# Mixers: input transposes first in a phase, one group of scores behind the channel mixer's turn, the token mixer's share last in the mixed outputs

## The chip, the cores and the metric

One core of a Trainium2 chip runs the whole program. The metric is the device time in microseconds (us) of one execution, given as a median over several executions. The engines of the core are called as in the profile: PE is TensorE's matmul, PEld its weight load, DVE is VectorE, ACT is ScalarE, POOL is GpSimd, SP is SyncE, which here issues all DMAs.

## What is computed

Three stages follow each other. A recurrence over 768 positions in 8 heads of width 40 gives `x` of shape (4, 768, 320). Then comes an attention layer with four experts, of which each position keeps two, and then a mixer over positions and one over channels:

```python
def _moe_ref(x, w_gate, wq, wk, wv, wo):      # x: (4, 768, 320), E = 4 experts, Hd = 64
    logits = x @ w_gate                        # top 2 of 4, softmax over the two
    for e in range(E):
        q, k, v = x @ wq[e], x @ wk[e], x @ wv[e]
        scores = scale * (q @ k.transpose(0, 2, 1))     # causal, softmax over k
        ye = a @ v @ wo[e]
        out += mask * w * ye

def _moe2_ref(x, w_tok1, w_tok2, w_ch1, w_ch2):
    xt = x.transpose(0, 2, 1)
    h = np.maximum(xt @ w_tok1, 0.0) @ w_tok2
    u = x + h.transpose(0, 2, 1)
    h2 = np.maximum(u @ w_ch1, 0.0) @ w_ch2
    return u + h2
```

## The kernel before

The program is one block for the recurrence (until about 580 us of the span) and one block, `mixers`, for the rest. The change touches `mixers` alone.

**Phases.** `mixers` runs five phases, p = 0 to 4. In phase p the attention of batch entry a = p and the channel mixer of entry m = p − 1 are interleaved; phase 0 has attention alone and phase 4 the channel mixer alone. A phase has 33 steps j, and attention unit n = j − 5 is treated in step j. Each engine runs the same nested loop over p and j by a hand-written order (PE from L1292, ACT from L1387, DVE from L1545), and the list `fills` (L908) repeats that order to number the products, so that semaphore counts come out of it. Every engine is strictly in order, so an instruction that waits holds up all behind it on that engine.

**Names used below.**
- x(h,i): three transposes of the input into one bank (`turn_x`, L1138), half h = 0, 1, columns i = 0 to 2; drained by ACT (L1343) and then DVE (L1465, L1468) into `xts`. Steps 0 (h = 0) and 1 (h = 1).
- q or k(pair,h): 8 matmuls for queries or keys of a pair of experts (`qk`, L1147), drained by ACT (L1351) and DVE (L1477); for keys in phases 1 to 3 POOL copies a half (L1111). q(0,0) in step 1, k(0,0) in step 2, k(0,1) in step 3, k(1,0) in step 15, q(1,1) in step 17. Each needs the last x of its half drained.
- s(n): the scores of unit n (`scores`, L1166, matmuls of L1186 to L1189). From phase 1 on there is one score area, so s(n) waits until s(n − 1) is drained: a maximum by DVE (L1512), its scaling (L1513), an exponential by ACT (L1368) with a read of its sum. s(12), the first of the second pair, also needs q(1,0) and k(1,0).
- c(i) and y(i): the channel mixer's turns, c(i) 16 matmuls into a bank (`channels_in`, L1252), drained by ACT (L1375) and DVE (L1531); y(i) 12 matmuls into `ybank` (`channels_out`, L1267). `mlp_turns` spreads 18 of each over the steps of a phase: c(0) in step 0, none in step 1, c(1) in step 2, y(0) in step 3, y(7) and c(9) in step 16.
- t(n), o(k), bk(k): transposes of the probabilities (L1197), product with the values (L1212), and its transpose back (L1219).
- h(0), h(1): the token mixer's hidden products in the last step (`tokens_hidden`), drained by ACT into `hn` (L1432, L1433). Then, after the steps, u(h,i): six mixed outputs (`mixed`, L1243), each with 6 matmuls from `wo` and `ots` and 4 from `hn` and `wt2`, drained by ACT (L1437) and DVE (L1538, L1541).

**The banks.** All products but s and y go to a ring of four banks (`begin`, L1131): the product with number r waits until the one with number r − 4 is drained. `freed` waits for a product's drains, `until` leaves out a wait that has been met before. c(0) waits besides for u(0,2).

All matmuls made by `product` have the line L1051, so their rows are told apart by their operands: `bank<-xts,wo` and `bank<-wt,hn` are u, `bank<-us,wc` is c, `ybank<-wc,h` is y, `bank<-xts,wqkv` is q and k.

Of the kernel before, what the change touches and what calls it, by code (L numbers as in the profile page):

```python
# [16 lines left out]
B, H, S, D = 4, 8, 768, 40  # L17
# [805 lines left out]
HALF = S // 2  # L823
# [6 lines left out]
def mixers(nc, sems, shared, x_dram, wqkvg_d, wo_d, wt1_d, wt2_d, wc1_d, wc2_d, consts, out):  # L830
# [3 lines left out]
    NU = NBLK * NE  # L834
    PAIRU = 2 * NBLK
# [14 lines left out]
    def x_fills(j):  # L850

        return [(j, i) for i in range(3)] if j < 2 else []
# [22 lines left out]
    def mlp_turns(j):  # L875
# [9 lines left out]
        done = [max(turns_till(i) for i in range(k + 1)) for k in (j, j + 1)]  # L885
        return range(done[0], done[1])

    def late_turn(n):

        u = (n - PAIRU) // 2 - 2  # L890
        return u if n % 2 == 0 and 0 <= u < NBLK else None
# [16 lines left out]
    fills = []  # L908
    for p in range(B + 1):
        a, m = p, p - 1  # L910
        for j in range(NSTEP):
            n = j - ATT
            if a < B and 0 <= n + 1 < NU:
                fills.append(("s", a, n + 1))
            if a < B:
                fills += [("qk", a, x, pair, h) for x, pair, h in qk_fills(j)]
            if m >= 0:
                for x in mlp_turns(j):
                    if x % 2 == 0 and x // 2 < PIECES:
                        fills.append(("c", m, x // 2))  # L920
                    if x % 2 and x // 2 % PPC == 0 and x // 2 > 0:
                        fills.append(("y", m, x // 2 // PPC - 1))
            if a < B:
                fills += [("x", a, h, i) for h, i in x_fills(j)]
                if late_turn(n) is not None:
                    fills.append(("ot", a, late_turn(n)))
                fills += [("v", a, w) for w in v_fills(j)]
                if out_pair(n) is not None:
                    fills.append(("o", a, out_pair(n)))
                if back_pair(n) is not None:  # L930
                    fills.append(("bk", a, back_pair(n)))
                if 0 <= n < NU:
                    fills += [("t", a, n, i) for i in range(len(t_parts(n)))]
                fills += [("G", a, k) for k in tokens_in_turns(a, n)]
                if j == NSTEP - 1:
                    fills += [("h", a, k) for k in range(2)]
        if a < B:
            fills += [("u", a, h, i) for h in range(2) for i in range(3)]
# [18 lines left out]
    with ExitStack() as ctx:  # L957
# [21 lines left out]
        hn = sb("hn", [P, 2, DX])  # L979
# [69 lines left out]
        def product(o, pairs, first=True, last=True):  # L1049
            for n, (l, rr) in enumerate(pairs):  # L1050
                m = nc.tensor.matmul(o, l, rr, start=first and n == 0, stop=last and n == len(pairs) - 1)  # L1051
            return m
# [62 lines left out]
        def _(pe):  # L1115
# [9 lines left out]
            def freed(s):  # L1125
                if s in v_pos:
                    until(free_v, v_pos[s] + 1)
                if s in a_pos:
                    until(free_a, a_pos[s] + 1)
# [112 lines left out]

            def mixed(a, h, i):  # L1243
                o = begin(("u", a, h, i))
                freed(("h", a, 1))
                freed(("ot", a, NBLK - 1))
                cs, ts = slice(i * P, (i + 1) * P), slice(h * HALF, (h + 1) * HALF)
                pairs = [p for k in range(2) for p in hi_lo(lambda n: wo[:, n, k, cs], lambda n: ots[:, 2 * n + k, ts])]
                pairs += [(hn[:, k, cs], wt2[:, k, ts]) for k in range(2)]
                product(o[:, 0:HALF], pairs).then_inc(full, 1)  # L1250

            def channels_in(m, i):  # L1252
                c, q = i // PPC, i % PPC
# [38 lines left out]
            for p in range(B + 1):  # L1292
                a, m = p, p - 1
                for j in range(NSTEP):
                    n = j - ATT
                    if a < B and 0 <= n + 1 < NU:
                        scores(a, n + 1)
                    if a < B:
                        for x, pair, h in qk_fills(j):
                            qk(a, x, pair, h)  # L1300
                    if m >= 0:
                        for x in mlp_turns(j):
                            if x % 2 == 0 and x // 2 < PIECES:
                                channels_in(m, x // 2)
                            if x % 2 and x // 2 > 0:
                                channels_out(m, x // 2 - 1)
                    if a < B:
                        if late_turn(n) is not None:
                            turn_attended(a, late_turn(n))
                        for h, i in x_fills(j):  # L1310
                            turn_x(a, h, i)
                        for w in v_fills(j):
                            values(a, w)
                        if out_pair(n) is not None:
                            attend(a, out_pair(n))
                        if back_pair(n) is not None:
                            turn_back(a, back_pair(n))
                        if 0 <= n < NU:
                            turn_probs(a, n)
                        for k in tokens_in_turns(a, n):  # L1320
                            tokens_in(a, k)
                        if j == NSTEP - 1:
                            for k in range(2):
                                tokens_hidden(a, k)
                if a < B:
                    for h in range(2):
                        for i in range(3):
                            mixed(a, h, i)

        @block.scalar  # L1330
        def _(act):
# [55 lines left out]
            for p in range(B + 1):  # L1387
                a, m = p, p - 1
                for j in range(NSTEP):
                    n = j - ATT  # L1390
                    if p == 0 and j == 0:
# [2 lines left out]
                        cp(negb[:, :], on[:, 4, 0:P], ACT.Copy).then_inc(cast, 1)  # L1394
                        cp(identb[:, :], ident[:, :], ACT.Copy).then_inc(cast, 1)
                        cp(eyes[:, :], on[:, 0:3, :].rearrange("p a b -> p (a b)")[:, 0:DM + 2 * P], ACT.Copy).then_inc(cast, 1)
                    if a < B and 0 <= n + 1 < NU:
                        exps(a, n + 1)
                    if a < B:
                        for x, pair, h in qk_fills(j):  # L1400
# [1 line left out]
                    if m >= 0:  # L1402
                        for x in mlp_turns(j):
                            if x % 2 == 0 and x // 2 < PIECES:
                                channels_in(m, x // 2)
                            if x % 2 and x // 2 % PPC == 0 and x // 2 > 0:
                                channels_out(m, x // 2 // PPC - 1)
                    if a < B:
                        if late_turn(n) is not None:
                            u = late_turn(n)  # L1410
                            o = drain(("ot", a, u))[:, 0:2 * P].rearrange("p (k t) -> p k t", k=2)
                            cp(ots[:, 0:2, u * P:(u + 1) * P], o, ACT.Copy).then_inc(free_a, 1)
                        for h, i in x_fills(j):
                            turn_x(a, h, i)
                        for w in v_fills(j):
                            values(a, w)
                        if n == 2:
                            gates(a)
                        if out_pair(n) is not None:
                            k = out_pair(n)  # L1420
                            cp(oraw[:, k % 2, :], drain(("o", a, k))[:, 0:P], ACT.Copy).then_inc(free_a, 1)
                        if 0 <= n < NU:
                            for i, (j0, j1) in enumerate(t_parts(n)):
                                if t_by_act(("t", a, n, i)):
                                    cp(probt[:, n % 2, j0 * P:j1 * P], drain(("t", a, n, i))[:, 0:(j1 - j0) * P], ACT.Copy)\
                                        .then_inc(free_a, 1)
                        for k in tokens_in_turns(a, n):
                            cp(gt[:, 0, k, :], drain(("G", a, k))[:, 0:DTOK], ACT.Copy).then_inc(free_a, 1)
                        if j == NSTEP - 1:
                            for k in range(2):  # L1430
                                o = drain(("h", a, k))
                                cp(hn[:, k, 0:DM], o[:, 0:DM], ACT.Relu)  # L1432
                                cp(hn[:, k, DM:DX], o[:, 2 * P:DM], ACT.Relu).then_inc(free_a, 1)  # L1433
# [6 lines left out]
        def _(dve):  # L1440
# [104 lines left out]
            for p in range(B + 1):  # L1545
                a, m = p, p - 1
                for j in range(NSTEP):
                    n = j - ATT
                    if a < B and 0 <= n + 1 < NU:
                        maxes(a, n + 1)  # L1550
                    if a < B:
                        for x, pair, h in qk_fills(j):
# [1 line left out]
                    if m >= 0:  # L1554
                        for x in mlp_turns(j):
                            if x % 2 == 0 and x // 2 < PIECES:
                                channels_in(m, x // 2)
                    if a < B:
                        if late_turn(n) is not None:
                            u = late_turn(n)  # L1560
                            ts = slice(u * P, (u + 1) * P)
                            o = drain(("ot", a, u))[:, 0:2 * P].rearrange("p (k t) -> p k t", k=2)
                            v.tensor_tensor(ots[:, 2:4, ts], o, f(ots[:, 0:2, ts]), ALU.subtract).then_inc(free_v, 1)
                        for h, i in x_fills(j):
                            turn_x(a, h, i)
                        if n in (1, 2, 3):
                            gates(a, n - 1)
                        if back_pair(n) is not None:
# [106 lines left out]
```

## Time and profile before

| | us |
|---|---|
| median of 3 runs | 1246.15 (1245.8 to 1246.78) |
| profiled execution, its own time | 1243.43 |
| its span | 1241.6 |
| PE busy, of the span | 1131.3 (91%) |
| PEld busy | 979.7 (79%) |
| DVE, ACT, POOL busy | 645.8, 471.3, 341.8 |

The recurrence takes the first 580 us. The four phases with attention end at about 695, 853, 1010 and 1169 us, and phase 4 runs to the end. The profiled execution lies 2.7 us below the median of the timed runs; its span is 1.8 us shorter than its own time.

To read it: the timeline of a stretch gives one line for each run of like instructions, with their start, their time, engine, line, output and inputs, count, and in square brackets the idle time of the engine ahead of them with what ended it. Matmul ends are modelled. PEclk is the granted clock of TensorE, where 1.0 is 2.4 GHz and 0.5 is 1.2 GHz.

### The profile page before, as it was taken

How to read it: one execution, taken by the hardware profiler on the slowest of the kernel's cores; microseconds unless marked ns; L12 is line 12 of the kernel's file. 1: busy time of each engine (PE TensorE's matmuls, PEld its weight loads, DVE VectorE, ACT ScalarE, POOL GpSimd, SP SyncE). 2: the span in 40 equal slices, each digit the busy share in tenths (PEclk: the TensorE clock that was granted, in tenths of full speed). 3: DMA queues.
4: the chain of work that ended last, by engine and by line, in shares of the span. 5: the costliest groups of instructions: out<-in, count | busy, mean ns of one | idle time of the engine just before them, and what ended most of it. 6: DMA issues, size and time to landing. Idle time of an engine off the chain costs nothing.

```text
span 1241.6 us, 29701 instructions
## 1 busy us (share of the span) xinstructions
PE 1131.3 (91%) x11950; PEld 979.7 (79%) x11950; DVE 645.8 (52%) x1756; ACT 471.3 (38%) x1380; POOL 341.8 (28%) x576
## 2 busy tenths in 40 slices
PE   2189999999999999996877999998999999999998
PEld 1167888888888888884766798997989979889898
DVE  8966666667665554553664344433455434454111
ACT  6143444444444332323554334333344333443211
POOL 6248648459386282100360000000000000000000
PEclk9989999999999999997889999999999999999999
DMA  8454363453643512222231000001000010000000
GB/s 191 135 137 109 85 175 84 117 147 84 161 111 83 132 50 79 55 83 61 73 120 39 1 1 12 12 2 49 1 11 12 1 50 1 11 12 1 12 12 22
DMA packets 101117, 78.65 MB, mean 63 GB/s; under 512 B 68109, under 2 KB 92677, under 8 KB 100981
## 3 DMA queue, kind: packets, MB, share of 16 engines
q1 hardware_dynamic: 100980, 76.76, 23.2%
q8 instruction: 95, 1.56, 0.5%
q14 instruction: 42, 0.34, 0.1%
HBM read 62.58 MB, written 14.16 MB: 62 GB/s over the span
## 4 chain that ended last, share of the span: by engine, by line
PE 43%; DVE 5%; ACT 4%; issue 1%; DMA 0%; SPq 0%; ACTq 0%; DVEq 0%
PE bank L1051 23%; PE ybank L1051 10%; PE bank L1212 3%; PE bank L1197 2%; DVE mx L1512 2%; PE sbank L1186 1%; ACT probs L1368 1%; PE sbank L1187 1%; PE ybank L1288 1%; DVE h L1531 1%; ACT h L1375 1%; DVE on L1525 1%; ACT qks L1351 1%; PE bank L1225 1%; PE sbank L1189 0%
## 5 line engine op out<-in xcount | busy, mean ns | idle before, releaser
L1051 PE MATMUL bank<-us,wc 128*128 128x256 f32 x1152 | 151.6, 284 | 0.0
L1051 PE MATMUL ybank<-wc,h 128*128 128x320 f32 x864 | 144.5, 314 | 0.0
L1051 PEld LDWEIGHTS bank<-us,wc 128*128 128x128 f32 x1152 | 142.8, 189 | 1.6 <-issue 0.5
L1531 DVE SCALAR_TENSOR_TENSOR h<-bank,h 128x512 fp32r<-128x512 f32 x72 | 49.8, 691 | 179.3 <-ACT h L1375 179.3
L1111 POOL CAST qks<-qks 64x384 fp32r<-64x384 f32 x24 | 12.1, 503 | 443.6 <-ACT qks L1351 443.1
L1051 PEld LDWEIGHTS ybank<-wc,h 128*128 128x128 f32 x864 | 129.0, 189 | 0.2
L1368 ACT ACTIVATE probs<-sbank,nm 128x128 f32<-128x128 f32 (+5 forms) x84 | 53.3, 635 | 127.5 <-DVE nm L1513 127.5
L746 DVE SCALAR_TENSOR_TENSOR stt<-cbank,total,bd 120x120 f32<-120x120 f32 (+1 forms) x198 | 67.0, 339 | 58.0 <-PE cbank L516 47.8
L387 POOL TENSOR_TENSOR invs<-invs,outer 128x31 f32<-128x31 f32 (+15 forms) x155 | 85.9, 554 | 12.1
L382 POOL TENSOR_TENSOR outer<-mats,invs 128x31 f32<-128x31 f32 (+15 forms) x155 | 80.5, 519 | 19.0 <-DMA invs<-in_eye 9.6
L348 POOL TENSOR_TENSOR amask<-pack,hm 120x384 f32<-120x384 f32 (+1 forms) x66 | 54.5, 827 | 110.8 <-PE rot L459 110.6
L1375 ACT ACTIVATE h<-bank 128x512 fp32r<-128x512 f32 x72 | 43.0, 597 | 107.5 <-PE bank L1051 105.8
L516 PE MATMUL cbank<-stt,phi 120*120 120x120 f32 (+1 forms) x374 | 79.3, 294 | 1.6 <-DVE stt L746 1.2
L807 DVE TENSOR_TENSOR ystage<-rot,scalet 128x120 f32<-128x120 f32 (+1 forms) x66 | 18.4, 279 | 107.2 <-PE rot L575 107.2
L359 POOL TENSOR_TENSOR pack<-pack,suffix 120x256 f32<-120x256 f32 (+1 forms) x66 | 47.1, 713 | 97.6 <-DVE scale L735 71.4
L1051 PE MATMUL bank<-xts,wqkv 128*128 128x384 f32 x256 | 56.7, 366 | 16.1 <-DVE xts L1468 12.5
L648 ACT ACTIVATE alv<-rot 128x120 f32<-128x120 f32 (+1 forms) x66 | 17.6, 266 | 137.2 <-PE rot L442 137.2
L431 PE MATMUL rot<-amaskn,pack 120*32 120x96 f32 (+1 forms) x528 | 25.4, 282 | 43.7 <-DVE rvmat L706 19.7
L638 ACT ACTIVATE amaskn<-pack,hm 120x128 f32<-120x128 f32 x192 | 61.8, 391 | 8.7 <-POOL pack L361 8.7
L516 PEld LDWEIGHTS cbank<-stt,phi 120*120 120x120 f32 (+1 forms) x374 | 53.0, 181 | 13.1 <-DVE stt L746 6.7
L1051 PEld LDWEIGHTS bank<-xts,wqkv 128*128 128x128 f32 x256 | 47.1, 203 | 19.2 <-DVE xts L1468 14.0
L1512 DVE TENSOR_REDUCE mx<-sbank 128x1 f32<-128x128 f32 (+5 forms) x84 | 52.0, 619 | 19.1 <-PE sbank L1189 18.3
(155 smaller groups left out, 2669.8 us busy)
## 6 DMA issues: line engine op xcount, KB each, us to landing
pack<-in_em SPq DMA_DIRECT2D x17, 720.0 KB, 6.5
rmask<-in_rz SPq DMA_DIRECT2D x60, 180.0 KB, 2.6
pack<-in_em SPq DMA_DIRECT2D x60, 120.0 KB, 2.2
decay<-in_wz SPq DMA_DIRECT2D x17, 255.0 KB, 4.3
vtok<-in_vn SPq DMA_DIRECT2D x6, 640.0 KB, 5.5
probs<-x_scratch SPq DMA_DIRECT2D x4, 960.0 KB, 5.4
out<-yst SPq DMA_DIRECT2D x24, 160.0 KB, 1.9
x_scratch<-ystage SPq DMA_DIRECT2D x60, 60.0 KB, 1.6
```

Of the source, the lines that this page charges most:

```text
L348: return nc.gpsimd.tensor_tensor(dst, src.unsqueeze(1).to_broadcast([R, nh, P]), hm[0:R, 0:nh].unsqueeze(2).to_broadcast([R, nh, P]), ALU. ...
L359: nc.gpsimd.tensor_tensor(kx, kx, suf.unsqueeze(1).to_broadcast([R, 2, CPB, C]), ALU.mult)
L382: nc.gpsimd.tensor_tensor(prod, mats[:, 0:t, t:t + 1].to_broadcast([P, t, w]), invs[:, t:t + 1, t:C].to_broadcast([P, t, w]), ALU.mult).th ...
L387: nc.gpsimd.tensor_tensor(tgt, tgt, prod, ALU.subtract).then_inc(inv_step, 1)
L516: mm(cbank[0:R, c, P:P + R], phi[0:R, s % 2, c, 0:R], state(s, c), start=False, stop=True, skip_group_check=True).then_inc(chain_full, 1)
L638: last = cp(amaskn[0:R, f % PF, j, :], pack1[0:R, f // PER % P1, f % PER, AVEC, :], ACT.Copy, scale=hm[0:R, j:j + 1])
L746: v.scalar_tensor_tensor(state(s, c + 1), cbank[0:R, c, P:P + R], total[0:R, to, g, (c + 1) % CPB:(c + 1) % CPB + 1], bd[0:R, 0:R], ALU.mu ...
L1051: m = nc.tensor.matmul(o, l, rr, start=first and n == 0, stop=last and n == len(pairs) - 1)
L1368: cp(prob[:, n % 2, 0:w], score_bank(a, n)[:, 0:w], ACT.Exp, bias=nm[:, n % 2, :], scale=SCORE_SCALE, accum_out=sums[:, n % 8:n % 8 + 1]). ...
L1375: cp(h2[:, i % 3, 0, :, :], o, ACT.Relu).then_inc(free_a, 1)
L1512: then(v.reduce_max(mx[:, n % 2, :], score_bank(a, n)[:, 0:w], AX.X))
L1531: v.scalar_tensor_tensor(h2[:, i % 3, 1, :, :], o, 0.0, f(h2[:, i % 3, 0, :, :]), ALU.max, ALU.subtract)\
```

## The change

Three moves, in the list `fills` and in the loops of PE, ACT and DVE alike; no instruction is added or removed.

1. x(h,i) goes to the head of its step. In step 0 of phases 1 to 3 the transposes now stand ahead of c(0), which stood ahead of them. In step 1 of phases 0 to 3 they stand ahead of q(0,0), which stood ahead of them. The ring's numbers move along: its order was u(0,0) to u(1,2), c(0), x(0,0) to x(0,2), q(0,0), x(1,0) to x(1,2), k(0,0), c(1); it is now u(0,0) to u(1,2), x(0,0) to x(0,2), c(0), x(1,0) to x(1,2), q(0,0), k(0,0), c(1).
2. s(12) goes behind y(7) and c(9) in step 16. Phase 0 has no such turns, so its order stays.
3. In each u(h,i) the wait for h(1)'s drain goes behind the 6 matmuls from `wo` and `ots`, ahead of the 4 from `hn`.

```diff
+    def scores_late(n):
+
+        return n == PAIRU
+
...
             n = j - ATT
-            if a < B and 0 <= n + 1 < NU:
+            if a < B:
+                fills += [("x", a, h, i) for h, i in x_fills(j)]
+            if a < B and 0 <= n + 1 < NU and not scores_late(n + 1):
                 fills.append(("s", a, n + 1))
             if a < B:
                 fills += [("qk", a, x, pair, h) for x, pair, h in qk_fills(j)]
...
             if a < B:
-                fills += [("x", a, h, i) for h, i in x_fills(j)]
+                if 0 <= n + 1 < NU and scores_late(n + 1):
+                    fills.append(("s", a, n + 1))
                 if late_turn(n) is not None:
                     fills.append(("ot", a, late_turn(n)))
...
             def mixed(a, h, i):
                 o = begin(("u", a, h, i))
-                freed(("h", a, 1))
                 freed(("ot", a, NBLK - 1))
                 cs, ts = slice(i * P, (i + 1) * P), slice(h * HALF, (h + 1) * HALF)
                 pairs = [p for k in range(2) for p in hi_lo(lambda n: wo[:, n, k, cs], lambda n: ots[:, 2 * n + k, ts])]
-                pairs += [(hn[:, k, cs], wt2[:, k, ts]) for k in range(2)]
-                product(o[:, 0:HALF], pairs).then_inc(full, 1)
+                product(o[:, 0:HALF], pairs, last=False)
+                freed(("h", a, 1))
+                product(o[:, 0:HALF], [(hn[:, k, cs], wt2[:, k, ts]) for k in range(2)], first=False).then_inc(full, 1)
...
                 a, m = p, p - 1
                 for j in range(NSTEP):
                     n = j - ATT
-                    if a < B and 0 <= n + 1 < NU:
+                    if a < B:
+                        for h, i in x_fills(j):
+                            turn_x(a, h, i)
+                    if a < B and 0 <= n + 1 < NU and not scores_late(n + 1):
                         scores(a, n + 1)
...
                     if a < B:
+                        if 0 <= n + 1 < NU and scores_late(n + 1):
+                            scores(a, n + 1)
                         if late_turn(n) is not None:
                             turn_attended(a, late_turn(n))
-                        for h, i in x_fills(j):
-                            turn_x(a, h, i)
                         for w in v_fills(j):
                             values(a, w)
```

The loops of ACT and DVE are changed in the same way as PE's, with `exps` and `maxes` in the place of `scores`.

## Rows read from the trace of the kernel before

**Rows 1.** Busy time by stretch: length, then PE, PEld, DVE, ACT, POOL, PEclk, DMA.
```profile
800.00:900.00 100.00, 95.02 (x695) 86.65 (x693) 39.42 (x99) 35.05 (x87) 2.01 (x4) 1.00 0.06 20
```

**Rows 2.** PEld's waits, 700 to 1242 us: total, times, longest.
```profile
PEld bank L1051 <- DVE xts L1468: 7.1, 3, 2.4
...
PEld sbank L1186 <- DVE qks L1477: 4.8, 3, 1.6
...
PEld bank L1051 <- ACT hn L1433: 2.7, 3, 0.9
```

**Rows 3.** Timeline, 838 to 882 us: the end of phase 1 and head of phase 2.
```profile
852.63 2.16 PEld L1051 LDWEIGHTS bank<-us,wc 128*128 128x128 f32 x16
...
853.67 0.56 DVE L1541 TENSOR_TENSOR us<-bank,us 64x384 fp32r<-64x384 f32 x1 [1.78 <-ACT us L1437]
854.74 1.01 PEld L1144 LDWEIGHTS bank<-ident,probs 128*128 128x128 f32 x9
...
855.66 0.69 DVE L1531 SCALAR_TENSOR_TENSOR h<-bank,h 128x512 fp32r<-128x512 f32 x1 [1.43 <-ACT h L1375]
856.27 1.01 DVE L1465 TENSOR_TENSOR xts<-bank,xts 128x384 fp32r<-128x384 f32 x2
857.32 0.56 DVE L1468 TENSOR_TENSOR xts<-bank,xts 64x384 fp32r<-64x384 f32 x1
858.10 1.35 PEld L1051 LDWEIGHTS bank<-xts,wqkv 128*128 128x128 f32 x8 [2.36 <-DVE xts L1468]
...
861.51 1.34 PEld L1051 LDWEIGHTS bank<-xts,wqkv 128*128 128x128 f32 x8 [0.99 <-DVE qks L1477]
...
862.84 2.00 PEld L1051 LDWEIGHTS bank<-us,wc 128*128 128x128 f32 x16
```

**Rows 4.** DMA issues of the page: the load of the next input.
```profile
probs<-x_scratch SPq DMA_DIRECT2D x4, 960.0 KB, 5.4
```

**Rows 5.** Timeline, 572 to 625 us: the head of phase 0.
```profile
589.42 2.42 PEld L1051 LDWEIGHTS bank<-xts,wqkv 128*128 128x128 f32 x8 [6.47 <-DVE xts L1468]
591.83 2.00 PEld L1144 LDWEIGHTS bank<-ident,probs 128*128 128x128 f32 x9
...
594.08 1.36 PEld L1051 LDWEIGHTS bank<-xts,wqkv 128*128 128x128 f32 x8 [0.25 <-DVE qks L1477]
```

**Rows 6.** Timeline, 896 to 935 us: steps 16 and 17 of phase 2.
```profile
921.48 0.64 PEld L1197 LDWEIGHTS bank<-ident,probs 128*128 128x128 f32 x6 [0.17 <-issue]
...
923.71 0.19 PEld L1186 LDWEIGHTS sbank<-qks 128*128 128x128 f32 x1 [1.60 <-DVE qks L1477]
...
924.33 0.29 DVE L1512 TENSOR_REDUCE mx<-sbank 128x1 f32<-128x128 f32 x1
...
925.10 0.19 ACT L1368 ACTIVATION_READ_ACCUMULATOR probs<-sbank,nm 128x1 f32 x1
925.80 1.98 PEld L1051 LDWEIGHTS bank<-us,wc 128*128 128x128 f32 x16
...
928.48 0.19 PEld L1186 LDWEIGHTS sbank<-qks 128*128 128x128 f32 x1
...
928.65 0.69 DVE L1531 SCALAR_TENSOR_TENSOR h<-bank,h 128x512 fp32r<-128x512 f32 x1 [3.85 <-ACT h L1375]
...
929.39 1.34 PEld L1051 LDWEIGHTS bank<-xts,wqkv 128*128 128x128 f32 x8 [0.47 <-DVE h L1531]
```

**Rows 7.** Timeline, 827 to 840 us: h(1), its drain and u(0,0).
```profile
836.14 1.80 PEld L1051 LDWEIGHTS bank<-wo,gt 128*128 128x128 f32 x12
...
838.58 0.22 ACT L1433 ACTIVATE hn<-bank 128x64 f32<-128x64 f32 x1
838.85 1.00 PEld L1051 LDWEIGHTS bank<-xts,wo 128*128 128x128 f32 x6 [0.91 <-ACT hn L1433]
838.85 1.32 PE L1051 MATMUL bank<-xts,wo 128*128 128x384 f32 x6 [0.64 <-ACT hn L1433]
```

**Rows 8.** Busy time by stretch, 1016 to 1020 us: the head of phase 3.
```profile
1016.00:1020.00 4.00, 4.00 (x19) 3.75 (x18) 2.20 (x5) 2.27 (x5) 0.00 (x0) 0.62 0.02 4
```

More of the change, by code:

```diff
@@ L1396, in _ @@
                         cp(eyes[:, :], on[:, 0:3, :].rearrange("p a b -> p (a b)")[:, 0:DM + 2 * P], ACT.Copy).then_inc(cast, 1)
-                    if a < B and 0 <= n + 1 < NU:
+                    if a < B:
+                        for h, i in x_fills(j):
+                            turn_x(a, h, i)
+                    if a < B and 0 <= n + 1 < NU and not scores_late(n + 1):
                         exps(a, n + 1)
@@ L1408, in _ @@
                     if a < B:
+                        if 0 <= n + 1 < NU and scores_late(n + 1):
+                            exps(a, n + 1)
                         if late_turn(n) is not None:
@@ L1412, in _ @@
                             cp(ots[:, 0:2, u * P:(u + 1) * P], o, ACT.Copy).then_inc(free_a, 1)
-                        for h, i in x_fills(j):
-                            turn_x(a, h, i)
                         for w in v_fills(j):
@@ L1548, in _ @@
                     n = j - ATT
-                    if a < B and 0 <= n + 1 < NU:
+                    if a < B:
+                        for h, i in x_fills(j):
+                            turn_x(a, h, i)
+                    if a < B and 0 <= n + 1 < NU and not scores_late(n + 1):
                         maxes(a, n + 1)
@@ L1558, in _ @@
                     if a < B:
+                        if 0 <= n + 1 < NU and scores_late(n + 1):
+                            maxes(a, n + 1)
                         if late_turn(n) is not None:
@@ L1563, in _ @@
                             v.tensor_tensor(ots[:, 2:4, ts], o, f(ots[:, 0:2, ts]), ALU.subtract).then_inc(free_v, 1)
-                        for h, i in x_fills(j):
-                            turn_x(a, h, i)
                         if n in (1, 2, 3):
```

## Prediction

> **What bounds the kernel now.** The engine shares come first. In a stretch of an inner phase PE is busy 95.0 of 100 us and DVE and ACT under 40 [rows 1], so the mixers are one long in-order queue of TensorE and only its gaps can be won; the chain of work that ended last passes through DVE and ACT only in such gaps. The table of PEld's waits then says which gaps there are, and the timeline where each stands. I measure a gap on PEld: weight loads lie back to back where nothing waits, so a later start of a group is a later end of the phase. Of the waits in phases 1 to 3 three kinds concern this change at once [rows 2]: q(0,0) for the drain of x(0,2) (3 times, 7.1 us), u(0,0) for `hn` (2.7 us here, and once more at the end of phase 0) and s(12) for the split of k(1,0) (3 times, 4.8 us). Two more stand right behind these in the timeline: k(0,0) waits 0.99 us for q(0,0)'s drain [rows 3], and q(1,1) 0.47 us for c(9)'s [rows 6]. As they repeat in each phase alike, I work each out once, in phase 2.
>
> **Move 1, phases 1 to 3.** No work goes; only the order does. Before, from the last weight load of u(1,2) at 852.63: c(0), 9 transposes, gap 2.36, q(0,0) at 858.10, 9 transposes, gap 0.99, k(0,0) at 861.51, c(1) at 862.84 [rows 3]. The gaps sum to 3.35. Now the new order by the same durations, in the same clock:
> - x(0,0) to x(0,2) from 852.63. Their ring partners are u(0,2), u(1,0) and u(1,1), drained by then, the last one 2.3 us before u(1,2). The 9 loads take 1.01: to 853.64.
> - c(0) now takes the bank of u(1,2), which DVE leaves at 853.67 + 0.56 = 854.23. It starts at about 854.3: a **new wait of 0.66**. It takes 854.74 − 852.63 = 2.11: to 856.4.
> - DVE drains x(0,i) meanwhile, from 854.23, in 1.01 + 0.04 + 0.56 = 1.61: done at 855.85, so the transposes' drains are hidden behind c(0). That is the point of the move.
> - x(1,0) to x(1,2): 856.4 to 857.4; partners x(0,0) to x(0,2), drained.
> - q(0,0) now has c(0) as ring partner. From the first weight load of c(0) to the end of DVE's L1531 it took 856.35 − 852.63 = 3.72, so that bank is free at 854.3 + 3.72 = 858.0: a **second new wait of 0.6**. q(0,0) runs from 858.0 to 859.4.
> - k(0,0) has x(1,0) as partner. DVE has it behind c(0)'s drain: 858.0 + 0.5 = 858.5, in time. The 0.99 is gone. k(0,0) ends at 860.7, and c(1) (partner x(1,1), about 859.0) starts there.
>
> c(1) starts at 860.7 in place of 862.84. Gaps of 3.35 became 1.25, so **2.1 us a phase, 6.3 us in three**. Neither new wait is in the trace. They could be nothing if DVE came earlier (3.35 a phase, 10 in all), or each as long as the old one of its place (nothing won); I take the worked value, as every term in it is a row, and allow 1.3 to 3.0 a phase. What gets worse: c(0)'s ring partner is now the product immediately ahead of the transposes, and DVE has x(0,i) ahead of c(0)'s drain, but that queue is empty by then. The transposes also move 2.1 us towards the load of the next input; SP has issued it by the end of h(1), it lands 5.4 us after its issue [rows 4], and between h(1) and the transposes lie the six u, 852.63 − 838.85 = 13.8 us, so nothing waits. No other queue is passed: SP and POOL have no step of their own between, and POOL's copy of k(0,0) only comes earlier.
>
> **Move 1, phase 0.** There is no c here. q(0,0) starts at 589.42, behind 6.47 us of idle PE, for the drain of x(0,2); behind it 9 transposes of 2.00 at the lower clock and a gap of 0.25 stand ahead of k(0,0), which runs from 594.08 to 595.44 [rows 5]. Now the second set of transposes fits in the 6.47 (its banks come free while x(0,i) is drained, at most 0.1 of it sticks out), and k(0,0) starts at about 591.9. It is 2.2 earlier but begins at the lower clock, where 8 loads took 2.42 in place of 1.36; with most of it slow it ends at 594.2, 1.2 earlier than before. k(0,1) waits besides for x(1,2), which is now drained long before, so a little more comes back there. ACT then has four copies of a key product to do, about 2 us each, and sets the pace of the next steps, so I take **1.5 us**, between 0 (ACT's queue is full anyhow) and 2.3 (all of 2.00 + 0.25). The rest of phase 0 is a chain of scores, maximum, exponential and transposes that hangs on this start, so it carries.
>
> **Move 2.** Before: the weights of t(10) end at 921.48 + 0.64 = 922.12, s(12) waits 1.60 until 923.71, y(7) follows 0.35 later, c(9) at 925.80, then bk(4) and t(11), s(13) at 928.48, and q(1,1) at 929.39 after 0.47 for c(9)'s drain [rows 6]. So s(12) costs 0.35, y(7) 1.74, and c(9), bk(4) and t(11) together 2.68. Now: y(7) at 922.12, c(9) at 923.86 (its partner k(1,0) is drained by 923.7, which is what s(12) used to wait for), s(12) at 925.8 without a wait, s(13) could start at 923.86 + 2.68 + 0.35 = 926.9. But it waits for the drain of s(12), and **DVE now has c(9) ahead of that maximum**: c(9)'s drain ends 929.34 − 925.80 = 3.54 after its first load, at 927.40; from the start of the maximum to the end of ACT's sum read it was 925.29 − 924.33 = 0.96, so s(13) starts at about 928.45. The wait of 1.60 has become one of 1.55 at s(13). Behind it q(1,1) finds c(9) drained long ago: it starts 0.44 after s(13), at 928.9 in place of 929.39. **0.5 us a phase, 1.5 in three.** If s(13) waited for nothing the move would bring 1.60 + 0.47 = 2.07 a phase, 6.2 in all; if DVE or ACT were 0.5 later than worked out, nothing. I take the worked value. Queued behind PE's wait at s(13) are q(1,1) and o(5), and ACT and DVE idle until they come; no one else waits. In phase 0 the order of step 16 is unchanged.
>
> **Move 3.** h(1)'s weights end at 836.14 + 1.80 = 837.94, and u(0,0) starts at 838.85, when ACT's L1433 has ended at 838.80 [rows 7]. The 6 matmuls that now stand ahead need 1.00 of loads, 837.94 to 838.94, and by then `hn` is there; their own needs (`ots`, and the bank of the last late transpose) were met 5 us before. So 0.91 at each of four phase ends: **3.6 us**. It could be 0.64 each by the idle time of the matmul row, 2.6 in all. First the row: PE's gap is 0.64 and PEld's 0.91 for the same wait. The Trainium skill, Perfetto Trace Analysis, Per-engine timelines, says that the profiler computes a matmul's end from its size and does not observe it; by this rule the starts are to be believed and the 0.64 is short of the true idle time, and the sum is 3.6 rather than 2.6. I go by the starts in any case, since the weight loads move by that much. u(0,0) to u(1,2) then follow at their old pitch.
>
> **The sum.** 6.3 + 1.5 + 1.5 + 3.6 = 12.9 us. Against the profiled execution's own 1243.43 that is 1230.5; against the median of the runs, which is what is predicted, 1246.15 − 12.9 = **1233.2 us**. The 2.7 us between the two belong to what differs between executions, and I carry them along unchanged.
>
> **Rivals.**
> - *The clock at a phase head.* In phase 3 the granted clock is 0.62 in the mean of 1016 to 1020 us [rows 8], so part of it at 1.2 GHz, right behind the gap of 2.4 us ahead of q(0,0). In phases 1 and 2 the same gap has no such fall. A mean of 0.62 over 4 us is 3 us at 0.5; with 8 loads of 2.42 there for 1.36 [rows 3, 5] that is at most 3 × 0.44 = 1.3 us, of which the 0.99 ahead of k(0,0) hides a part: I take 0.8. With gaps of 0.66 and 0.6 it may not fall, and the likewise lower clock of phase 0 may rise a little earlier: 1 to 2 us more, some 1231.7. The Trainium skill, TensorE: Matmul & The Clock Gate, What's actually happening, says that the clock is low unless activity keeps it up; by that rule the shorter gaps cost no clock and the time is this rival's. The trace agrees at one head in three. Chance 0.2, as an addition.
> - *The wait at s(13) eats more than it worked out to, and ACT eats the gain of phase 0.* For it speaks that both stand on queues, not on single rows; against it that the rows add up to the same wait. Then 3.0 are missing: 1236.2. Chance 0.2.
> - *The ring gives back what the transposes bring.* The new waits of c(0) and q(0,0) would be as long as the old ones; then only moves 2 and 3 and phase 0 are left, 6.6 us: 1239.6. Against it stands that u(1,2)'s drain ends 1.6 us after PE could start x. Chance 0.07.
> - *Slower.* One mechanism could do it: more of the mixers at 1.2 GHz, because the gaps, though shorter, are now two at each head. At that clock a group of loads takes up to twice its time (8 loads 2.42 for 1.36), so each microsecond at the lower clock costs up to 0.44. To eat 12.9 us it needs 29 us more of it, where the whole stretch of [rows 8] stood at 0.62 for 4 us and cost 0.8. Above that it is slower, at 40 us more 1251. Chance 0.02. Nearly all of it would show as PEclk.
>
> **How the numbers follow.** The forecast, 1233.2 with its own bounds, has 0.5. Its range from the bounds of the terms is 1229 (3.0 a phase in move 1, and the clock's 0.8 back) to 1237 (move 1 at 1.3 a phase and move 2 nothing); the first two rivals lie in it. Leaving out the ring case and a double gain, the range is 1228.5 to 1237.5. A measurement of this kernel can tell about 0.2%, 2.5 us, from no change. Faster than 1243.7 are all cases but the slower one and a small rest in which two moves fail at once: 0.95. Within 0.2%: 0.03. Slower: 0.02.
>
> **What would show it.** In the timeline of a phase head: x right behind u(1,2); c(0) waiting about 0.7 for DVE's L1541; q(0,0) waiting about 0.6 for L1531 and no longer for L1468; k(0,0) without a wait. In step 16: s(12) without a wait, s(13) with about 1.5, named ACT or ACT's sequencer, q(1,1) without. At the phase end: the wait for L1433 gone from the table. The forecast is wrong if a wait that is not in this list appears at a head, if s(13)'s exceeds 2, or if PEclk differs over more than a few microseconds.

## The result, and the profile after

| | before | after |
|---|---|---|
| median | 1246.47 (4 runs) | 1231.03 (4 runs, 1226.88 to 1232.56) |
| profiled execution, its own time | 1243.43 | 1226.88 |
| its span | 1241.6 | 1225.1 |

The ratio is 0.9877 with a 95% interval of 0.9856 to 0.9897, which is 12.8 to 18.0 us less; by the medians it is 15.4 less. Forecast were 12.9 us less, 1233.2 in a range of 1228.5 to 1237.5. So 1231.03 lies in the range, and the forecast gain lies just inside the interval. The profiled execution of the changed kernel is the fastest of its four, 4.2 us under their median, so the two spans may not simply be subtracted; the table of phases further down does without them.

Lines of the code after the change have moved on by 7 in PE's part (L1051 is L1058, L1186 is L1193) and by 10 to 16 in ACT's and DVE's (L1512 is L1525, L1531 is L1544, L1541 is L1554, L1468 is L1481).

First the busy time of each engine by stretch, in the kernel after, with the columns of [rows 1]; the second and third rows are heads of phases 2 and 3.

```profile
800.00:900.00 100.00, 97.74 (x712) 89.11 (x712) 41.77 (x108) 37.29 (x90) 2.02 (x4) 1.00 0.06 19
...
844.00:860.00 16.00, 15.38 (x110) 14.53 (x109) 8.35 (x15) 6.97 (x16) 2.02 (x4) 1.00 0.01 2
998.00:1014.00 16.00, 15.38 (x112) 14.72 (x111) 8.34 (x15) 7.29 (x16) 2.02 (x4) 1.00 0.00 1
```

PE is busy 97.7 of 100 us in place of 95.0, and the head of phase 3 is at the full clock, where [rows 8] had 0.62. The table of PEld's waits in the kernel after, 690 to 1242 us, in the columns of [rows 2]:

```profile
PEld sbank L1193 <- DVEq L1527: 4.7, 3, 1.6
...
PEld bank L1058 <- DVE h L1544: 3.3, 6, 0.7
...
PEld bank L1058 <- DVE us L1554: 1.3, 3, 0.4
```

The waits of q(0,0) for x(0,2) and of u(0,0) for `hn` are gone. The first row is s(13) waiting for the drain of s(12) (for the same wait the row of the matmul names ACT's sequencer); it took the place of s(12)'s own wait. The second holds three of q(0,0) for c(0) (0.67 each) and three of k(1,0) (0.44 each, as before); the third is c(0) waiting for u(1,2). The timeline of the head of phase 2 in the kernel after answers to [rows 3]:

```profile
844.38 0.14 PEld L1151 LDWEIGHTS bank<-ident,probs 128*128 128x128 f32 x1
...
844.70 0.90 PEld L1151 LDWEIGHTS bank<-ident,probs 128*128 128x128 f32 x8 [0.18 <-issue]
...
845.42 0.56 DVE L1554 TENSOR_TENSOR us<-bank,us 64x384 fp32r<-64x384 f32 x1 [1.77 <-ACT us L1450]
...
846.04 1.94 PEld L1058 LDWEIGHTS bank<-us,wc 128*128 128x128 f32 x16 [0.43 <-DVE us L1554]
...
847.07 0.56 DVE L1481 TENSOR_TENSOR xts<-bank,xts 64x384 fp32r<-64x384 f32 x1
847.92 1.01 PEld L1151 LDWEIGHTS bank<-ident,probs 128*128 128x128 f32 x9
...
848.85 0.69 DVE L1544 SCALAR_TENSOR_TENSOR h<-bank,h 128x512 fp32r<-128x512 f32 x1 [1.22 <-ACT h L1385]
...
849.60 2.75 PEld L1058 LDWEIGHTS bank<-xts,wqkv 128*128 128x128 f32 x16 [0.67 <-DVE h L1544]
...
852.34 2.00 PEld L1058 LDWEIGHTS bank<-us,wc 128*128 128x128 f32 x16
```

One reads: the nine transposes, c(0) after 0.43, nine transposes, and then q(0,0) and k(0,0) in one row of 16 loads after 0.67, without a gap between them, and c(1) directly behind. DVE's L1481, which held q(0,0) before, ends at 847.63, 2 us ahead of need. Steps 16 and 17 answer to [rows 6]:

```profile
910.93 0.64 PEld L1204 LDWEIGHTS bank<-ident,probs 128*128 128x128 f32 x6 [0.17 <-issue]
...
911.53 1.77 PEld L1058 LDWEIGHTS ybank<-wc,h 128*128 128x128 f32 x12
...
913.26 2.00 PEld L1058 LDWEIGHTS bank<-us,wc 128*128 128x128 f32 x16
...
915.19 0.19 PEld L1193 LDWEIGHTS sbank<-qks 128*128 128x128 f32 x1
...
916.13 0.69 DVE L1544 SCALAR_TENSOR_TENSOR h<-bank,h 128x512 fp32r<-128x512 f32 x1 [2.43 <-ACT h L1385]
916.74 0.28 DVE L1525 TENSOR_REDUCE mx<-sbank 128x1 f32<-128x128 f32 x1
...
917.51 0.19 ACT L1378 ACTIVATION_READ_ACCUMULATOR probs<-sbank,nm 128x1 f32 x1
...
917.86 0.19 PEld L1193 LDWEIGHTS sbank<-qks 128*128 128x128 f32 x1 [1.55 <-DVEq L1527]
...
918.21 1.37 PEld L1058 LDWEIGHTS bank<-xts,wqkv 128*128 128x128 f32 x8
```

s(12) starts at 915.19 without a wait, c(9)'s drain stands ahead of its maximum on DVE (916.13, then 916.74), and s(13) waits 1.55 for it. q(1,1) at 918.21 waits no more. The end of the phase, where [rows 7] had a gap of 0.91:

```profile
828.80 1.80 PEld L1058 LDWEIGHTS bank<-wo,gt 128*128 128x128 f32 x12
...
830.56 1.03 PEld L1058 LDWEIGHTS bank<-xts,wo 128*128 128x128 f32 x6
831.57 1.01 PEld L1058 LDWEIGHTS bank<-wt,hn 128*128 128x128 f32 x4
```

### The profile page after: what moved, and what is told of

It reads as the page before. It is cut to its first block, busy times and chain, and to the rows that moved or that the text cites. A ratio compares the mean times of both kernels' runs of the same rounds, so it can differ in the third digit from the quotient of the medians.

```text
span 1225.1 us, 29704 instructions
## 1 busy us (share of the span) xinstructions
PE 1124.8 (92%) x11950; PEld 974.7 (80%) x11950; DVE 646.5 (53%) x1756; ACT 470.9 (38%) x1380; POOL 342.4 (28%) x576
## 3 DMA queue, kind: packets, MB, share of 16 engines
q8 instruction: 95, 1.56, 0.5%
## 4 chain that ended last, share of the span: by engine, by line
PE 43%; DVE 5%; ACT 3%; issue 1%; DMA 0%; SPq 0%; ACTq 0%; DVEq 0%
PE bank L1058 23%; PE ybank L1058 10%; PE bank L1219 3%; PE bank L1204 2%; DVE mx L1525 2%; PE sbank L1193 1%; ACT probs L1378 1%; PE sbank L1194 1%; PE ybank L1295 1%; ACT h L1385 1%; DVE h L1544 1%; DVE on L1538 1%; PE bank L1232 1%; DVE probs L1589 0%; PE sbank L1196 0%
## 5 line engine op out<-in xcount | busy, mean ns | idle before, releaser
L1058 PE MATMUL bank<-us,wc 128*128 128x256 f32 x1152 | 150.9, 283 | 0.6 <-DVE us L1554 0.6
L1058 PE MATMUL ybank<-wc,h 128*128 128x320 f32 x864 | 144.5, 314 | 0.0
L1058 PEld LDWEIGHTS bank<-us,wc 128*128 128x128 f32 x1152 | 142.5, 189 | 2.1 <-DVE us L1554 1.3
L1544 DVE SCALAR_TENSOR_TENSOR h<-bank,h 128x512 fp32r<-128x512 f32 x72 | 49.8, 692 | 175.2 <-ACT h L1385 175.2
L1058 PEld LDWEIGHTS ybank<-wc,h 128*128 128x128 f32 x864 | 129.0, 189 | 0.2
L1525 DVE TENSOR_REDUCE mx<-sbank 128x1 f32<-128x128 f32 (+5 forms) x84 | 52.1, 620 | 18.8 <-PE sbank L1196 18.3
L571 PE MATMUL rot<-kbc,rvmat 128*128 128x120 f32 (+1 forms) x384 | 61.6, 297 | 0.0
L681 ACT ACTIVATE snt<-rot 120x480 f32<-120x480 f32 (+1 forms) x66 | 36.8, 558 | 60.6 <-PE rot L528 60.6
```

The lines of the kernel that those rows point to most:

```text
L571: mm(o[:, j * R:(j + 1) * R], rvmat[:, y % RING, j, :], kbc[:, y % RING, 0, 0:R], start=False, stop=False, skip_group_check=True)
L1525: then(v.reduce_max(mx[:, n % 2, :], score_bank(a, n)[:, 0:w], AX.X))
L1544: v.scalar_tensor_tensor(h2[:, i % 3, 1, :, :], o, 0.0, f(h2[:, i % 3, 0, :, :]), ALU.max, ALU.subtract)\
```

## The experiments

Two questions were open. Do the moves bring what the rows say, each by itself, and do they add up (theory A)? And where does the surplus of 2.5 us over the forecast come from: from the moves working together (B), or from the clock (C)? The surplus is not firm by time alone: the forecast 12.9 lies in the interval of 12.8 to 18.0, and the kernel before, 1246.47 here in 4 runs, had a median of 1244.9 in the 40 runs beside the experiments. The lengths of the phases in the profiles have to decide. All kernels were timed against the kernel before.

The clearest reading is the length of a phase, from one h(0) (the row `bank<-wo,gt` of PEld) to the next. It leaves out the recurrence, whose end moved between 579.7 and 587.1 us from one profiled execution to the other. "Phase 0" is from its first transpose to its h(0), the end is from the last h(0) to the end of the span.

| kernel | median | ratio, 95% | phase 0 | 1 | 2 | 3 | end |
|---|---|---|---|---|---|---|---|
| before | 1246.47 | | 97.58 | 157.39 | 157.37 | 158.08 | 90.05 |
| after | 1231.03 | 0.9877 (0.9856 to 0.9897) | 93.24 | 153.51 | 153.53 | 153.61 | 89.14 |
| move 3 alone | 1242.51 | 0.9981 (0.9966 to 0.9997) | 98.13 | 156.38 | 156.45 | 157.72 | 89.15 |
| move 2 alone | 1243.28 | 0.9981 (0.9965 to 0.9997) | 98.27 | 157.35 | 157.44 | 157.39 | 90.05 |
| move 1 alone | 1235.84 | 0.9926 (0.9904 to 0.9947) | 96.15 | 155.11 | 155.14 | 155.16 | 90.06 |
| move 1, phase 0 alone | 1243.23 | 0.9990 (0.9974 to 1.0005) | 95.81 | 158.06 | 158.63 | 157.37 | 90.06 |
| half of move 1 | 1235.03 | 0.9918 (0.9905 to 0.9931) | 95.89 | 155.23 | 155.21 | 155.18 | 90.06 |
| s(12) between y(7) and c(9) | 1227.27 | 0.9856 (0.9842 to 0.9869) | 95.72 | 152.58 | 152.56 | 152.61 | 89.14 |
| x within the mixed outputs | 1229.70 | 0.9869 (0.9850 to 0.9888) | 95.41 | 152.38 | 152.44 | 152.43 | 89.14 |
| both of these | 1224.43 | 0.9827 (0.9807 to 0.9847) | 95.68 | 151.43 | 151.46 | 151.44 | 89.14 |

Each phase 1 to 3 includes move 3's place at the end of the phase ahead of it. As the median of the kernel before differed between the batches, the ratios are what to compare. A row of phases is that of one profiled execution.

**Move 3 alone.** The diff of `mixed` as above, and nothing else.

> The kernel before with move 3 alone. Theory A (each move is worth the wait of TensorE that it removes, and the moves add up): the wait for L1433 at the four phase ends goes, 0.91 us each, so 3.6 us less. Rival B (what the changed kernel won beyond the forecast came from the moves working together): clearly less than 3.6. Rival C (the clock of phase 0 and of the head of phase 3 differs from execution to execution, whatever the order): 3.6 from the phase ends, and on top up to 3 us either way in phase 0, at a place that this kernel does not touch.

Measured 0.9981, 0.4 to 4.2 us less, so theory A's 3.6 lies in the interval and 0 does not. The places show it more sharply: the end is 0.90 shorter, and phases 1 and 2 are 0.92 to 1.01 shorter.

**Move 2 alone.**

```diff
-            if a < B and 0 <= n + 1 < NU:
+            if a < B and 0 <= n + 1 < NU and not scores_late(n + 1):
                 fills.append(("s", a, n + 1))
...
+                if 0 <= n + 1 < NU and scores_late(n + 1):
+                    fills.append(("s", a, n + 1))
```

> The kernel before with move 2 alone. Theory A: s(12)'s wait of 1.60 is replaced by one of about 1.55 at s(13), and q(1,1)'s wait of 0.47 goes: 0.5 to 0.7 us in each of phases 1 to 3, so 1.5 to 2.0 us in all, hard to tell from nothing by time, plain in the timeline. Rival (the new wait at s(13) is longer than the one removed where the other moves are absent): nothing or a loss.

The medians give 0.9981, 0.4 to 4.4 us less, which holds the 1.5 to 2.0 of theory A. The phases seem to say that nothing was won: 157.35 to 157.44 against 157.37. But here the granted clock fell at all three heads. This is the busy time by stretch of this kernel, at the heads of phases 2 and 3:

```profile
858.00:862.00 4.00, 4.00 (x19) 3.69 (x18) 2.13 (x4) 2.27 (x5) 0.00 (x0) 0.57 0.00 0
1015.00:1019.00 4.00, 4.00 (x18) 3.69 (x17) 1.38 (x3) 1.80 (x5) 0.00 (x0) 0.57 0.00 0
```

In the kernel before, the phase with that fall is 0.7 longer than its neighbours (158.08 to 157.38). Cutting a phase in two at c(1) keeps the clock and the move apart, since the fall lies ahead of c(1) and step 16 behind it. These are c(1) and the next h(0) of phase 2 in this kernel, and then the next h(0) in the kernel before, whose c(1) is at 862.84 in [rows 3]:

```profile
862.68 2.01 PEld L1064 LDWEIGHTS bank<-us,wc 128*128 128x128 f32 x16
...
992.71 1.80 PEld L1064 LDWEIGHTS bank<-wo,gt 128*128 128x128 f32 x12
```

```profile
993.51 1.80 PEld L1051 LDWEIGHTS bank<-wo,gt 128*128 128x128 f32 x12
```

Behind c(1) it is 992.71 − 862.68 = 130.03 against 993.51 − 862.84 = 130.67. In the three phases the move brings 0.75, 0.64 and 0.67, **0.7** in the mean. Ahead of c(1) the heads are 0.7 longer. So the clock took in this execution what the move had brought. Its timeline at step 16:

```profile
923.63 1.98 PEld L1064 LDWEIGHTS bank<-us,wc 128*128 128x128 f32 x16
925.53 0.19 PEld L1199 LDWEIGHTS sbank<-qks 128*128 128x128 f32 x1
...
928.21 0.19 PEld L1199 LDWEIGHTS sbank<-qks 128*128 128x128 f32 x1 [1.56 <-DVEq L1539]
...
928.56 1.36 PEld L1064 LDWEIGHTS bank<-xts,wqkv 128*128 128x128 f32 x8
```

Here s(13) waits 1.56, as in the changed kernel, and q(1,1) follows 0.35 behind it in place of 0.91 (929.39 − 928.48 in [rows 6]). The wait is not longer without the other moves.

**Move 1 alone.** The `x_fills` lines at the head of the step in all loops; s(12) and `mixed` as before.

> The kernel before with move 1 alone. Theory A: 2.1 to 2.3 us at each of three heads and 1.5 to 2.6 in phase 0, so 8 to 9.5 us. Together with the two kernels that have one of the other moves this should sum to the 15.4 us of the whole change, or to about 13 if the surplus is the clock's doing and not the moves'.

Measured 0.9926, so 9.2 us, and 2.24 a phase (157.38 − 155.14). The three moves alone sum by their ratios to 1.9 + 1.9 + 7.4 = 11.2 thousandths, 14.0 us, against 15.4 for the whole; the intervals are wider than that gap. By phases it fits within 0.1 us: 0.92 + 0.7 + 2.24 = 3.86, and the changed kernel is 157.38 − 153.52 = 3.86 shorter. Rival B falls: in phases 1 to 3 the moves add up.

**Move 1 in phase 0 alone.** The diff is against the changed kernel; moves 2 and 3 are taken back besides.

```diff
+    def x_first(a, j):
+
+        return a == 0
...
-            if a < B:
+            if a < B and x_first(a, j):
                 fills += [("x", a, h, i) for h, i in x_fills(j)]
...
+                if not x_first(a, j):
+                    fills += [("x", a, h, i) for h, i in x_fills(j)]
```

> The kernel before with move 1 in phase 0 alone: x(1,i) ahead of q(0,0) there, nothing else. Forecast of the prediction: 1.5 us. By the trace of the changed kernel: the head of phase 0 is 2.6 shorter from the first transpose to s(0), and the whole phase 4.3 shorter, of which 0.9 is move 3's wait ahead of u(0,0), which this phase stretch does not hold; so 2.6 to 4.3 if that is the order's doing. If the surplus comes from a clock that happened to rise earlier in that one execution, about 1.5 in the median.

By time this is unclear: 0.9990, whose interval reaches from 3.2 less to 0.6 more. By the table, phase 0 took 97.58, 98.13 and 98.27 in the three kernels with the old order, mean 98.0, and 95.41 to 96.15 in six kernels with the new one, mean 95.8. The two groups do not overlap, and their means differ by **2.2**, less than the 2.6 to 4.3 expected had the whole surplus of this phase been the order's. The 93.24 of the changed kernel's profiled execution stands alone. Its mean granted clock from the first transpose to h(0) was 0.91, against 0.84 to 0.88 in those six; this is the row of the changed kernel, with its loads for q(0,0), k(0,0) and k(0,1) and with s(0):

```profile
582.05:675.29 93.24, 70.85 (x518) 58.72 (x518) 57.97 (x157) 51.79 (x128) 33.73 (x40) 0.91 0.28 85
...
590.41 5.12 PEld L1058 LDWEIGHTS bank<-xts,wqkv 128*128 128x128 f32 x24
...
597.50 0.19 PEld L1193 LDWEIGHTS sbank<-qks 128*128 128x128 f32 x1
```

and this is move 1 alone, with the same instructions and 3 us more:

```profile
583.67:679.82 96.15, 75.75 (x518) 63.01 (x519) 59.39 (x157) 51.68 (x128) 33.69 (x40) 0.84 0.27 83
...
592.08 6.21 PEld L1058 LDWEIGHTS bank<-xts,wqkv 128*128 128x128 f32 x24
...
600.26 0.19 PEld L1193 LDWEIGHTS sbank<-qks 128*128 128x128 f32 x1
```

PE's busy time is 4.9 us less in the first, and the same 24 loads took 5.12 in place of 6.21. That the clock made all of the 2.6 us is argued, not shown: among the other six the mean clock does not order the lengths (0.84 with 95.41 and with 96.15, 0.88 with 95.68 and 95.89).

From the first transpose to s(0) it was 18.04 to 18.24 us with the old order and 16.22 to 16.61 in the six kernels with the new one, so 1.7 less. From s(0) to h(0) it was 79.54 to 80.02 and 79.07 to 79.56, so 0.5 less, which is no more than the scatter within either group. The first 1.7 of the 2.2 are the order's; for the last 0.5 the record does not tell.

The other half of rival C holds too, at the heads. In the four kernels that keep the old order at the heads of phases 1 to 3 the clock fell at 7 of 12 heads (1 in before, 1 with move 3, 3 with move 2, 2 here: this kernel's phases of 158.06 and 158.63). In the six with a new order it fell at none of 18. Each of the seven falls began 0 to 1.5 us behind the first load of q(0,0), which ends the gap. In phase 3 of the kernel before, q(0,0) starts at 1015.5:

```profile
1014.00:1016.90 2.90, 1.39 (x8) 1.42 (x9) 1.22 (x3) 0.15 (x1) 0.00 (x0) 1.00 0.00 0
1017.00:1020.40 3.40, 3.40 (x15) 3.19 (x14) 2.60 (x5) 2.27 (x5) 0.00 (x0) 0.50 0.02 5
```

Summed over the table's excess of these phases over undisturbed ones (0.7 + 1.3 + 3 × 0.7 + 0.7 + 1.3 = 6.1 in four executions, where the three of 0.7 are the heads of move 2 alone) the falls behind the gap cost 1.5 us in a mean execution, 0.7 in the least and 2.1 in the greatest, and with move 1 none was seen. That mean rests on four executions of four kernels.

**Half of move 1.** x(1,i) ahead of q(0,0), but x(0,i) still behind c(0): `x_first` returns `j == 1`. Moves 2 and 3 are left out, so it compares with move 1 alone.

> Only half of move 1: x(1,i) ahead of q(0,0) in step 1, while x(0,i) stays behind c(0) in step 0; moves 2 and 3 are left out. Theory A (the gain is in covering the drain of x(0,2) with other work): the ring then is u(1,2), c(0), x(0,i), x(1,i), q(0,0), k(0,0). c(0) starts without a wait, x(1,i) wait about 0.7 for the drains of c(0) and x(0,i), q(0,0) follows 0.2 later, k(0,0) without a wait, so c(1) starts as early as with both halves: 8 to 9.5 us, the same as move 1 whole. Rival (both halves are needed, since the transposes of h = 0 must stand ahead of c(0) for their drains to be covered): 3 to 5 us.

0.9918, 10.2 us, and 155.21 a phase against 155.14: the same within 0.1 us. The timeline of its head of phase 2:

```profile
848.53 2.16 PEld L1064 LDWEIGHTS bank<-us,wc 128*128 128x128 f32 x16
850.63 1.01 PEld L1157 LDWEIGHTS bank<-ident,probs 128*128 128x128 f32 x9
852.31 0.31 PEld L1157 LDWEIGHTS bank<-ident,probs 128*128 128x128 f32 x3 [0.67 <-DVE h L1556]
852.77 0.31 PEld L1157 LDWEIGHTS bank<-ident,probs 128*128 128x128 f32 x3 [0.16 <-DVE xts L1490]
853.24 0.31 PEld L1157 LDWEIGHTS bank<-ident,probs 128*128 128x128 f32 x3 [0.15 <-DVE xts L1490]
853.83 2.75 PEld L1064 LDWEIGHTS bank<-xts,wqkv 128*128 128x128 f32 x16 [0.28 <-DVE xts L1493]
```

Its waits are 0.67 + 0.16 + 0.15 + 0.28 = 1.26 a head, and those of the whole move 0.43 + 0.67 + 0.18 = 1.28. Moving x(0,i) ahead of c(0) brings nothing by itself: it hides their drains, but makes c(0) wait for u(1,2). What pays is to have work between x(0,i) and q(0,0), and none between q(0,0) and k(0,0), so that k(0,0)'s ring partner is x(1,0) and no longer q(0,0).

**s(12) between y(7) and c(9).** The changed kernel, with

```diff
                     if x % 2 == 0 and x // 2 < PIECES:
+                        if a < B and scores_late(n + 1):
+                            fills.append(("s", a, n + 1))
                         fills.append(("c", m, x // 2))
```

and the same in the loops; phase 0 as before.

> The changed kernel with s(12) one place earlier in phases 1 to 3: behind y(7) but ahead of c(9), so that DVE and ACT drain s(12) before c(9). Theory (the 1.55 at s(13) is there because c(9)'s drain stands ahead of s(12)'s maximum): s(13) waits for nothing, q(1,1) waits 0.4 to 0.5 for c(9) again, net 0.9 to 1.1 a phase, so 3 us less than the changed kernel. Rival (k(1,0) is not drained yet when s(12) comes, as before the change): s(12) waits and nothing is won.

152.58 in place of 153.52 a phase, 0.94 less, and a median 3.8 lower (the intervals of the two overlap). The timeline:

```profile
914.47 1.78 PEld L1060 LDWEIGHTS ybank<-wc,h 128*128 128x128 f32 x12
916.20 0.19 PEld L1195 LDWEIGHTS sbank<-qks 128*128 128x128 f32 x1
...
916.58 1.95 PEld L1060 LDWEIGHTS bank<-us,wc 128*128 128x128 f32 x16
...
919.24 0.19 PEld L1195 LDWEIGHTS sbank<-qks 128*128 128x128 f32 x1
...
920.16 1.34 PEld L1060 LDWEIGHTS bank<-xts,wqkv 128*128 128x128 f32 x8 [0.47 <-DVE h L1550]
```

s(13) waits for nothing and q(1,1) has its 0.47 back. So it was c(9)'s drain ahead of the maximum on DVE that made s(13) wait, as the prediction had it.

**x within the mixed outputs.** Also on the changed kernel. u(1,i) read only the second half of `ots`, so x(0,i) of the next entry, which overwrite the first, can stand between them:

```diff
+    def head(a):
+
+        m = a - 1
+        return [("x", a, 1, 0), ("qk", a, "q", 0, 0), ("x", a, 1, 1), ("c", m, 0), ("x", a, 1, 2)]
+
+    def ends(a):
+
+        x = [("x", a + 1, 0, i) for i in range(3)] if a + 1 < B else []
+        u = [("u", a, h, i) for h in range(2) for i in range(3)]
+        return u[:4] + x[:1] + u[4:5] + x[1:] + u[5:]
...
+            if 0 < a < B and j < 2:
+                fills += head(a) if j == 0 else []
+                continue
...
-            fills += [("u", a, h, i) for h in range(2) for i in range(3)]
+            fills += ends(a)
```

and the same in the loops.

> The changed kernel with x(0,i) of the next entry between the u(1,i) at the end of a phase (they overwrite only the half of xts that u(0,i) have read), and the head of the next phase in the order x(1,0), q(0,0), x(1,1), c(0), x(1,2), k(0,0), c(1). Theory (the waits that are left at a head, 0.43, 0.67 and 0.18, come from the ring partner of c(0) and of q(0,0)): every ring partner is drained in time, all three go, 1.3 us at each of three heads, 3.8 us less than the changed kernel. Rivals: the input is loaded only 5.4 us after the end of h(1), and x(0,0) comes about 8 us after it, so a wait of DMA could take their place; or k(0,0) waits for q(0,0)'s drain again.

152.42 a phase, 1.10 less. No transfer is waited for, and k(0,0) does not wait. That is the 0.43 and the 0.67. The 0.18 that I had counted as a third wait to go is still there, behind each of the three places where transposes now follow a u; the timeline shows two of them:

```profile
845.77 0.14 PEld L1165 LDWEIGHTS bank<-ident,probs 128*128 128x128 f32 x1
846.09 0.25 PEld L1165 LDWEIGHTS bank<-ident,probs 128*128 128x128 f32 x2 [0.18 <-issue]
...
848.43 0.14 PEld L1165 LDWEIGHTS bank<-ident,probs 128*128 128x128 f32 x1
848.75 0.58 PEld L1165 LDWEIGHTS bank<-ident,probs 128*128 128x128 f32 x5 [0.18 <-issue]
```

The median of 1229.70 is only 1.3 under the changed kernel's, where 3.3 were due by the phases. The recurrence explains it for the profiled execution (its mixers began at 587.1, the latest of all); for the medians it remains within the scatter of four runs each.

**Both.**

> The changed kernel with both edits of the two kernels ahead of this one. If waits of TensorE simply add up: 6.5 to 7 us less than the changed kernel, some 1224 us in the median, so 22 us below the kernel before. If the places that are gained are lost again further down: less than either edit's sum.

1224.43, ratio 0.9827, whose interval ends where the changed kernel's begins: 0.9847 to 0.9856. A phase takes 151.44, 2.08 less than in the changed kernel, where the two edits alone give 0.94 + 1.10 = 2.04. The waits add up, and this version is faster than both kernels.

## Where the prediction was right and where not, point by point

| | forecast | measured | |
|---|---|---|---|
| move 1, phases 1 to 3 | 6.3 | 3 × 2.24 = 6.7 | waits 0.66 and 0.6 forecast, 0.43 and 0.67 found |
| move 1, phase 0 | 1.5 | 2.2 | 1.7 of it by s(0) |
| move 2 | 1.5 | 3 × 0.7 = 2.1 | a wait of 1.55 at s(13) forecast and found |
| move 3 | 3.6 | 4 × 0.91 = 3.6 | |
| clock at the heads | 0, rival at 0.2 | 1.5, in the mean of four | the likeliest course had it wrong |
| sum | 12.9 | 16.1 | by the medians 15.4 |

- *Move 1* went through the ring as worked out: c(0) held by u(1,2), q(0,0) by c(0), k(0,0) free. c(0) waited 0.2 less because the nine transposes behind u took 1.23 (844.38 to 845.61) where 1.01 was taken from a place with c(0) ahead of them; that changes the wait and not the end. The same 0.2 came off c(0), no longer the product right behind u: 1.88 from its first load to the next transposes (846.04 to 847.92) for 2.11, and its bank was free 3.50 after its first load (849.54 − 846.04) for 3.72. So the 2.1 came out as 2.24. The load of the next input was issued just behind h(1)'s last weights and not by then, as the prediction has it; no transpose waited for it.
- *Phase 0* came out at 2.2 for 1.5. The head was sized well: up to s(0) move 1 alone gained 18.04 − 16.59 = 1.45, the six kernels 1.7. What came out otherwise is "so it carries", that the rest of the phase only hands on what the start gives: it was 0.5 shorter as well, and whether by the order or by the clock stays open.
- *Move 2*: the replaced wait came out as forecast, at the place and for the reason given. That it is right to the hundredth is luck: the rows named for it (927.40 and 0.96) give 928.36, and the 0.09 up to 928.45 has no row. Besides, q(1,1) followed s(13) by 0.35 and not by the 0.44 that I took from the old order, and s(13) came 0.04 sooner. From the end of t(10)'s weights to q(1,1) it was 929.39 − 922.12 = 7.27 and is 918.21 − 911.57 = 6.64. Here only the size was off, 0.5 for 0.6 to 0.7.
- *Move 3*: the weight load's gap of 0.91, not the matmul row's 0.64, is what came off at each of the four ends. There the rule of the Trainium skill (Perfetto Trace Analysis, Per-engine timelines), that a matmul's end is computed and not observed, agrees with the trace: the end of the kernel is 0.91 shorter (90.05 to 89.14).
- *The clock* is the step that was put wrongly. The prediction gave the rival 0.2, because one head in three showed the fall. Its price for that one head, 0.8, was good (0.7 measured); how often it comes was not. Four executions with the old order show 7 of 12, and 18 heads with shorter waits show none. By the rule of the Trainium skill (TensorE: Matmul & The Clock Gate, What's actually happening) that activity is what keeps the clock up, the shorter gaps cost none, and here the trace agrees. The rival's time, 1231.7, is the nearer one to 1231.03, but the interval holds both. One profile was too few to price an event that comes and goes.
- *The range*: its lower end by the terms is 1246.15 − 16.4 = 1229.75 and not 1229; nothing hangs on it.
- *The other rivals* fell: s(13) did not wait longer, the ring gave back 1.28 of 3.35 and not all, and nothing ran longer at the lower clock.

What stays open is why the profiled execution of the changed kernel had the higher clock in phase 0, and the 2.6 us that it is ahead of the others there. No kernel was run to hold that clock fixed, at the heads neither. The sum of 16.1 lies within the interval of the measured gain, 12.8 to 18.0; so does a sum without the clock's 1.5, so the median alone does not show that term.

## What to carry to other kernels

In a queue that one engine works through in order, work out a reorder by its ring partners: the product that stands four places ahead, when its drain ends, and what the draining engine has ahead of it. A move then turns one wait into another of a size that a few rows give, and whether it pays is decided by what else was waiting behind, as q(1,1) behind s(12), and k(0,0) behind q(0,0). Compare such kernels by the length of a phase between two like instructions: 0.1 us could be told there, where the medians scatter by 2.

## What was not expected

- A gap of 2.4 us of TensorE, between stretches in which it is busy throughout, is followed by a lower clock at some heads and not at others of the same program, at 7 of 12 over four kernels. With waits of 0.67 or less in its place, 1.28 a head in all or fewer, it was none of 18. A fall cost 0.7 to 1.3 us, mean clock 0.57 to 0.62 over 4 us.
- Transposes right behind `bank<-wt,hn` products lose 0.18 us, named issue, after the first; behind c(0) they did not ([rows 3], 1.01 for nine).
- Half of the first move gives all of its gain in phases 1 to 3 (155.21 against 155.14 a phase).
